# Reordering the lead-in of a fused gated-attention and MLP kernel

### What is the reference?

```python
# gated linear attention, B=4, H=8, S=768, D=48
for t in range(S):
    state = alpha[:, :, t, :, None] * state + einsum('bhd,bhe->bhde', k[:, :, t], v[:, :, t])
    y[:, :, t] = einsum('bhd,bhde->bhe', q[:, :, t], state)
x = y.transpose(0, 2, 1, 3).reshape(B, S, H * D)          # C = 384
# conv MLP, F1 = 1024, three taps along the sequence
h = maximum(x @ w_in, 0)
c = conv3(h, conv_w)
x = (h * sigmoid(c)) @ w_out
# layer norm and MLP, F2 = 1536
xn = (x - mean(x)) / sqrt(var(x) + 1e-6) * g_ln
out = x + maximum(xn @ w_ch1, 0) @ w_ch2
```

### What was edited?

Four groups of unread products go (8 ahead of the third and of the fourth chunk, 6 within each). In the third and fourth chunk the outputs and the state come directly behind the scores, and `a` of the fifth chunk behind them. The reciprocals of the fourth chunk are divided between the second and the third; those of the fifth and its `qk` go into the first window, behind its `hid` and `gate` items. Of the six pieces of `w_ch1` only the first is finished in the lead-in; the means, scalings and splits of most others, and the last piece of `w_out`, go beside the first `hid` items of the first window.

```diff
     def lead_in():
-        plan = [("keep", 4), ("a", 0)] + [("inv", (0, i)) for i in range(NI)] + [("qk", 0), ("small", 0), ("a", 1), ("keep", 8)]
-        beside = {0: [("stage", n) for n in IN[3:6]] + [("piece", IN[0]), ("piece", IN[1])],
-                  1: [("stage", OUT[0]), ("stage", OUT[1]), ("piece", IN[3]), ("piece", IN[4])],
-                  2: [("border", 0), ("mean", CH1[0]), ("stage", CH1[4]), ("stage", CH1[5]), ("stage", OUT[3]),
-                      ("piece", OUT[0]), ("piece", OUT[1])],
-                  3: [("mean", CH1[2]), ("piece", CH1[0]), ("piece", CH1[1])]}
-        behind = {0: [("piece", IN[2])] + [("stage", n) for n in CH1[0:3]],
-                  1: [("piece", IN[5]), ("gain", CH1[0]), ("gain", CH1[1]), ("stage", CH1[3]), ("stage", OUT[2])],
-                  2: [("mean", CH1[1]), ("gain", CH1[2]), ("gain", CH1[3]), ("piece", OUT[2]), ("gain", CH1[4]), ("gain", CH1[5])],
-                  3: [("mean", CH1[3]), ("piece", OUT[3]), ("piece", CH1[2])]}
-        for u in range(AHEAD + 1):
-            plan += [("sc", u), ("kt", u)] + [("inv", (u + 1, i)) for i in range(NI)]
-            if u < AHEAD:
-                plan.append(("qk", u + 1))
-            plan += beside[u]
-            if u + 2 <= AHEAD + 1:
-                plan.append(("a", u + 2))
-            plan += [("keep", 6), ("out", u), ("upd", u), ("x", u)] + behind[u]
-            if u < AHEAD:
-                plan.append(("keep", 8))
-        plan.append(("qk", AHEAD + 1))
+        def inverses(n, *parts):
+            return [("inv", (n, i)) for i in parts]
+        plan = [("keep", 4), ("a", 0)] + inverses(0, 0, 1, 2, 3) + [("qk", 0), ("small", 0), ("a", 1), ("keep", 8)]
+        plan += [("sc", 0), ("kt", 0)] + inverses(1, 0, 1, 2, 3) + [("qk", 1)]
+        plan += [("stage", n) for n in IN[3:6]] + [("piece", IN[0]), ("piece", IN[1])]
+        plan += [("a", 2), ("keep", 6), ("out", 0), ("upd", 0), ("x", 0), ("piece", IN[2])]
+        plan += [("stage", n) for n in CH1[0:3]] + [("keep", 8)]
+        plan += [("sc", 1), ("kt", 1)] + inverses(2, 0, 1, 2, 3) + [("qk", 2)]
+        plan += [("stage", OUT[0]), ("stage", OUT[1]), ("piece", IN[3]), ("piece", IN[4]), ("gain", CH1[0])]
+        plan += [("a", 3), ("keep", 6), ("out", 1)] + inverses(3, 0, 1) + [("upd", 1), ("x", 1)]
+        plan += [("piece", IN[5]), ("stage", CH1[3]), ("stage", OUT[2])]
+        plan += [("sc", 2), ("kt", 2)] + inverses(3, 2, 3) + [("qk", 3), ("border", 0)]
+        plan += [("stage", CH1[4]), ("stage", CH1[5]), ("stage", OUT[3]), ("piece", OUT[0])]
+        plan += [("out", 2), ("upd", 2), ("x", 2)]
+        plan += [("sc", 3), ("kt", 3), ("a", 4), ("mean", CH1[0]), ("piece", OUT[1]), ("gain", CH1[1])]
+        plan += [("out", 3), ("x", 3), ("upd", 3), ("mean", CH1[1]), ("piece", OUT[2]), ("piece", CH1[0]), ("gain", CH1[2])]
         return plan
     def with_pieces(plan):
-        beside = {("hid", 0): [("mean", CH1[4]), ("piece", CH1[3])],
-                  ("hid", 1): [("mean", CH1[5]), ("piece", CH1[4]), ("stage", CH2[0])],
-                  ("hid", 2): [("piece", CH1[5])],
-                  ("hid", 4): [("stage", CH2[1]), ("stage", CH2[2])],
+        last = AHEAD + 1
+        beside = {("hid", 0): [("mean", CH1[2]), ("piece", OUT[3]), ("gain", CH1[3])],
+                  ("hid", 1): [("mean", CH1[3]), ("piece", CH1[1]), ("gain", CH1[4])],
+                  ("hid", 2): [("mean", CH1[4]), ("piece", CH1[2]), ("gain", CH1[5]), ("mean", CH1[5]), ("piece", CH1[3])],
+                  ("hid", 3): [("piece", CH1[4]), ("stage", CH2[0])],
+                  ("hid", 4): [("inv", (last, 0)), ("piece", CH1[5]), ("stage", CH2[1]), ("stage", CH2[2])],
+                  ("hid", 5): [("inv", (last, 1))],
+                  ("gate", 5): [("inv", (last, 2)), ("inv", (last, 3))],
+                  ("gate", 7): [("qk", last)],
                   ("hid", 6): [("piece", CH2[0])],
                   ("hid", 7): [("piece", CH2[1])],
                   ("proj", 4): [("stage", CH2[3])],
```

### What did one profiled run look like?

The page is one execution under the profiler, slowest core; times in us unless marked ns, Lnnn a source line. Parts: engine busy times, 40 slices in busy tenths (PEclk is TensorE's granted clock), DMA queues, the critical chain, the costliest instruction groups (busy, mean ns, idle before and its releaser), DMA issues.

```text
span 661.4 us, 12888 instructions
## 1 busy us (share of the span) xinstructions
PE 635.4 (96%) x5141; PEld 606.0 (92%) x5141; DVE 517.0 (78%) x952; ACT 235.5 (36%) x470; POOL 82.9 (13%) x109
## 2 busy tenths in 40 slices
PE   6999789999999999999999999999999999999997
PEld 5888779999999999999999999999999999999897
DVE  6888975789977899779977899779987899139513
ACT  2576432234322542225322443215422343215310
POOL 1566221100001000000001000110000000000000
PEclk9999989999999999999999999999999999999999
DMA  8942215530251212630253203621144201100010
GB/s 190 263 125 58 71 33 127 126 90 0 58 137 47 84 25 49 156 97 1 46 111 85 83 13 55 163 60 36 37 93 109 88 2 31 19 35 2 7 30 36
DMA packets 123237, 47.65 MB, mean 72 GB/s; under 512 B 86799, under 2 KB 122410, under 8 KB 123178
## 3 DMA queue, kind: packets, MB, share of 16 engines
q1 hardware_dynamic: 113696, 34.23, 23.1%
q10 hardware_dynamic: 9482, 12.60, 5.7%
HBM read 37.37 MB, written 4.72 MB: 64 GB/s over the span
## 4 chain that ended last, share of the span: by engine, by line
PE 72%; DVE 18%; ACT 5%; issue 4%; ACTq 0%; DVEq 0%; POOL 0%; POOLq 0%
PE bank L944 8%; PE bank L950 7%; PE bank L945 7%; PE bank L965 6%; PE bank L969 6%; PE bank L964 6%; DVE cv L722 4%; PE bank L924 4%; PE bank L828 4%; PE bank L925 3%; PE bank L929 3%; PE bank L854 3%; PE bank L903 2%; PE bank L905 2%; PE bank L904 2%
## 5 line engine op out<-in xcount | busy, mean ns | idle before, releaser
L594 ACT ACTIVATE g_hi<-bank 128x384 fp32r<-128x384 f32 x96 | 47.1, 491 | 175.1 <-PE bank L950 175.1
L944 PE MATMUL bank<-x_hi,w_ch_hi 128*128 128x384 f32 x288 | 101.6, 353 | 0.6 <-ACT x_hi L583 0.6
L945 PE MATMUL bank<-x_hi,w_ch_lo 128*128 128x384 f32 x288 | 97.7, 339 | 0.0
L722 DVE SCALAR_TENSOR_TENSOR cv<-h,small_t,cv 128x384 f32<-128x384 f32 x128 | 81.4, 640 | 20.7 <-ACT cv L571 13.4
L965 PE MATMUL bank<-w_ch_lo,g_hi 128*128 128x384 f32 x288 | 97.1, 337 | 0.0
L964 PE MATMUL bank<-w_ch_hi,g_hi 128*128 128x384 f32 x288 | 96.3, 334 | 0.0
L762 DVE SCALAR_TENSOR_TENSOR g_lo<-bank,g_hi 128x384 fp32r<-128x384 f32 x96 | 51.4, 542 | 53.3 <-ACT g_hi L594 53.3
L683 DVE RECIPROCAL k_main<-decay 128x128 f32<-128x128 f32 x88 | 74.4, 909 | 13.3 <-PE bank L840 10.6
L489 POOL TENSOR_SCALAR_AFFINE_SELECT sc<-sc 128x512 f32<-128x512 f32 x48 | 29.4, 636 | 407.4 <-ACT sc L545 407.4
L924 PE MATMUL bank<-g_hi,w_out_hi 128*128 128x384 f32 x192 | 66.6, 347 | 11.5 <-DVE g_hi L738 11.5
L950 PE MATMUL bank<-x_lo,w_ch_hi 128*128 128x384 f32 x288 | 66.6, 340 | 0.0
(11 more groups left out here) (115 smaller groups left out, 1114.3 us busy)
## 6 DMA issues: line engine op xcount, KB each, us to landing
a_in<-in_alpha_dram SPq DMA_DIRECT2D x72, 96.0 KB, 2.2
q_in<-in_q_dram SPq DMA_DIRECT2D x72, 96.0 KB, 2.3
k_in<-in_k_dram SPq DMA_DIRECT2D x72, 96.0 KB, 2.4
v_in<-in_v_dram SPq DMA_DIRECT2D x24, 192.0 KB, 3.0
scratch<-scratch SPq DMA_DIRECT2D x128, 36.0 KB, 2.0
out_dram<-scratch ACTq DMA_DIRECT2D x24, 192.0 KB, 2.5
scratch<-in_moe_w_ch_dram ACTq DMA_DIRECT2D x9, 384.0 KB, 3.6
k_in<-in_k_dram SPq DMA_DIRECT2D x6, 192.0 KB, 4.9
```

The lines of the kernel that those rows point to most:

```text
L722: nc.vector.scalar_tensor_tensor(out=cv[:, n % LAG, :], in0=h[:, tiles1(g, n) % NH, w + tap:w + tap + W], scalar=taps[:, tap, n:n + 1], in ...
L944: pe.matmul(dst, hi[:, wcols], x2_hi[:, c, :], start=c == 0, stop=False)
L945: pe.matmul(dst, lo[:, wcols], x2_hi[:, c, :], start=False, stop=False)
```

### What were the times without the change?

| | |
|---|---|
| time, median of 3 runs | 663.43 us (663.34 to 663.43) |
| the profiled execution: time, span | 663.15 us, 661.4 us |
| busy over the span | PE 635.4 us (96%), DVE 517.0 (78%), ACT 235.5 (36%), POOL 82.9 (13%) |
| DVE busy, 30 to 40 us, 40 to 50 us | 9.93 us, 6.84 us |
| DVE busy, 50 to 60, 60 to 70, 70 to 80 us | 7.62 us, 9.45 us, 9.51 us |
| PE busy, 20 to 30, 30 to 40, 40 to 50 us | 9.71 us, 10.00 us, 10.00 us |
| PE busy, 60 to 70, 70 to 80, 80 to 90 us | 9.32 us, 7.35 us, 6.07 us |
| mean granted clock of PE | 1.00 up to 90 us, 0.83 from 90 to 100 us |

### Faster or slower?

New time over old: 1.0257, so slower.

The changed kernel takes 680.61 us (median of 4 runs, 679.29 to 681.47) against 663.43 us before: ratio 1.0257, 95% interval 1.0238 to 1.0277, slower by 17.2 us. The profiled execution took 681.47 us with a span of 679.6 us.

A forecast was written before the change was run, and what follows sets the result against it. It took TensorE's chain of waits to bound the lead-in and VectorE the first window. 9 us gained, 6.6 given back, 2 of waits filled, 2 of collisions added: about 2.4 us faster, 661.0 us, range 657.8 to 664.4.

The forecast's parts named there:

- VectorE gets two more centrings, 1.9 us, and one or two more collisions with GpSimd, 2 us; ScalarE's scalings are hidden: First window: two centrings add 1.9 us, GpSimd collisions 2 us; ScalarE's scalings are hidden or part of the same loss.
- The forecast's own unfavourable case: First window: first gates some 4 us later, four more collisions, window ends 2 us later, 665.5 us; slower given 0.18.
- The unread products stand on the path; without them, and with two means gone, the first `hid` comes 9 us earlier: Lead-in on TensorE: removing unread products saves 6.4 us, two means 2.6; first projection about 9 us earlier.
- State work moved ahead helps: Lead-in: state work moved ahead, counted within the first projection coming about 9 us earlier, with no size of its own.
- The fifth chunk's reciprocals and products cost 3.38 and 1.3 us in the window: First window, VectorE: moved reciprocals add 3.38 us and two products 1.3, part of the 6.6 us given back.
- A fall of TensorE's clock would add to that: TensorE where unread products are missing: a clock fall would add to the 665.5 us case; no size or own chance.

### Why was the prediction wrong?

The forecast was 661.0 us, faster by 2.4 us; the kernel became 17.2 us slower.

The main cause is the work on `w_ch1` that was moved from the lead-in (scalings, means, centrings, splits) to the first `hid` items, the first projections, of the first window. With that work put back, the splits of `w_out` along with it, and with the unread products still missing, the kernel took 669.7 instead of 680.6 us: 10.9 of the 17.2 us. From the first to the fifth `hid` it takes 11.5 us before, 23.5 after and 12.0 with it put back. The first `proj` may not begin until all six pieces of `w_ch1` are centred, since their means are formed in one of its accumulators. Before, four of the six were centred in the lead-in. After, four of the six remain behind the start of the first `hid`; each of these goes from ScalarE (scaling, 1.29 us) to TensorE (mean, about 1.5 us) to VectorE (centring, 0.95 us) there, while each engine does the taps, gates and weight copies of the window in the order of the plan. No engine was full; they waited for each other. Of the 12.0 us, TensorE's idle time makes 5.9 (6.59 us against 0.68), two more mean products about 3, and the slow clock 2.8 by the run that held it at full speed. Moving only the last mean behind the fourth `hid` gave nothing (682.3 us): the wait went to the first `proj`.

Point by point:

- "VectorE gets two more centrings, 1.9 us, and one or two more collisions with GpSimd, 2 us; ScalarE's scalings are hidden": this is the step that failed worst. Four microseconds were put down for what measured 12.0 in its stretch and 10.9 in the time. ScalarE's scalings and the collisions did not stay hidden but stood on the chain of waits: a scaling of 1.20 us ahead of the first gate, and an estimated 1.35 us of stretched taps ahead of the fifth centring. From the first `hid` to the end of the eighth `proj`, VectorE's taps, gate products and casts beside GpSimd subtractions took 10.5 us more in all than their usual lengths, against 6.4 before and 6.5 with the work put back: some 4 us added where 2 were put down. No run removes the collisions alone, so they are part of the 10.9 us. The work was priced as busy time of the tightest engine. It was a chain with a hard end, the first `proj`, and its length counted. The forecast's own unfavourable case, in which the scalings and splits delay the first gates, names the right place, but put the delay at 4 us and the end of the window at 2 us later than before; it was 17.
- "The unread products stand on the path; without them, and with two means gone, the first `hid` comes 9 us earlier": failed. It came 1.8 us later. The kernel before with only the four groups taken out took 664.2 us, ratio 1.0002, and its first `hid` came 1.0 us earlier. The products filled waits, so TensorE was hardly shown idle there. Without them the third chunk's outputs waited 0.76 us for its values to land, and the fourth chunk's waited 1.85 us until ScalarE had copied the scores, a copy that stands behind scalings of `w_ch1`. The chain of waits had followed TensorE's own order through products that nobody reads and did not show what would end the wait without them.
- "State work moved ahead helps": as far as the runs show it did the opposite. The fifth chunk's decays now come behind the scores of the fourth. In the sync queue the load of the fourth chunk's values stands behind a load that waits for those decays to be turned, so it was issued 4.9 us after the state product that freed its buffer (43.92 against 39.04 us) instead of 0.5 us (38.84 against 38.33), and TensorE waited 4.23 us. With the decays ahead again, on top of the other two parts put back, the time fell from 668.0 to 664.6 us (medians of 4 and 10 runs), and the wait for those outputs from 4.38 to 2.07 us; what was left of it was not the load, which had landed, but ScalarE's copy of the scores.
- "The fifth chunk's reciprocals and products cost 3.38 and 1.3 us in the window": right in place, and nearly in size. Put back, the stretch behind the fifth `hid` fell from 27.3 to 24.1 us; of the time 1.7 us by the medians, which is not clear of the noise in runs that scatter over 3 us.
- "A fall of TensorE's clock would add to that": it fell, to 0.69 in the ten microseconds from 30 us, after waits of 1.28 and 2.32 us. With unread products in the waits the clock stayed at 1.00 until 100 us and the kernel still took 680.2 us. So the slow clock was not the main cause: it made 2.8 of the 12.0 us between the first and the fifth `hid`. In the lead-in the unread products took about the time that the full clock saved, and what the clock alone costs there stays open.

The three parts put back, one upon another, lead from 680.6 to 669.7 (`w_ch1`), 668.0 (reciprocals) and 664.6 us (order of the decays); what is then left of the change is within 0.2% of the kernel before. The sizes of the second and third steps are less certain than that of the first. The kernel before, measured again beside these runs, took 663.9 us.

### What carries over to other kernels?

Before work is moved beside another stage, look for the item there that waits for all of it (here a shared accumulator bank), and add up the chain from engine to engine up to that item; busy time of the tightest engine is only a lower bound. Filler work on the critical chain proves nothing about what its removal gives: look for what would be waited for in its place, a load or another engine's work that stands behind unrelated items, and at what time that ends. When an item moves in one engine's order, check the queues that wait for it, since a load behind an unrelated wait in the same queue is delayed with it.

### What did the runs show of the hardware?

The Trainium skill says in "GPSIMD Engine Reference", section 8, Key points, that GpSimd shares its SBUF interfaces with VectorE and contends with VectorE instructions in a 2-port mode or with two SBUF inputs. The traces agree: during a GpSimd subtraction two taps, which read two inputs from SBUF, took 2.69 us instead of 1.34, while a centring, which reads one of its two inputs from a bank, took 0.95 us under such a subtraction, as without one. A cast took 1.85 us instead of 0.36 and ended about when the subtraction did, at 93.5 against 93.3 us; no run shows in which mode a cast runs.

Holding TensorE's clock at 1.00 from 30 to 100 us with unread products was worth 2.8 us in the stretch from the first to the fifth `hid` (20.7 against 23.5 us) and 0.4 us in the time (680.2 against 680.6 us). In the changed kernel the mean clock over that stretch was 0.85. The six products of the sixth mean, behind an idle time of 4.46 us, took 2.90 us against 1.46 us for the fifth mean, and the fourth `hid` behind them took 3.25 us to the next item where the fifth took 1.60.
